# Keys of a chunked recurrence turned as half blocks into two banks, with its outputs in one bank

## What was changed

The four 128x128 transposes of a chunk's keys become eight transposes of 64 rows each, the upper rows into bank 6 and the lower rows into bank 7, and one copy gathers both. The increments move from bank 6 to bank 5. The outputs of chunks 0 to 4 all go to bank 4, with a wait for the copy of the chunk before, and those of chunk 5 to bank 6. The banks of the two early mixer tiles are swapped, with one wait more.

```diff
 def out_banks(b, s):
-    return (4, 5) if early(b, s) and s == 1 else (6, 7)
+    return (4, 5) if early(b, s) and s == 0 else (6, 7)
+def out_bank(c):
+    return 6 if c == NT - 1 else 4
...
-                            nc.scalar.copy(kTs[:, c % 2, :], ps(7)).then_inc(kt_copied, 1)
+                            nc.scalar.copy(kTs[:, c % 2, :].rearrange("p (a h n) -> p h a n", h=2, n=64),
+                                           bank[3][:, :].rearrange("p (h a n) -> p h a n", h=2, n=64)[:, :, 0:PAIRS, :]
+                                           ).then_inc(kt_copied, 1)
...
-                            nc.scalar.copy(xn[:, c - 1, :], ps(4 + (c - 1) % 2)[:, 0:D]).then_inc(x_copied, 1)
+                            nc.scalar.copy(xn[:, c - 1, :], ps(out_bank(c - 1))[:, 0:D]).then_inc(x_copied, 1)
...
-                    state = ps(6)[:, 0:PAIRS * 2 * HD].rearrange("p (a n) -> p a n", a=PAIRS)
+                    state = ps(5)[:, 0:PAIRS * 2 * HD].rearrange("p (a n) -> p a n", a=PAIRS)
...
+                def turn_half(h, dst, src):
+                    own = slice(64 * h, 64 * h + 64)
+                    return nc.tensor.transpose(dst, src[own], ident[own, own])
                 def turn_k(c):
                     if c >= 1:
                         pe.wait_ge(kt_copied, upto(it, NT - 1, c))
                     for p in range(PAIRS):
-                        mm = nc.tensor.transpose(ps(7)[:, p * P:(p + 1) * P], k[:, p, c * P:(c + 1) * P], ident[:, :])
+                        for h in range(2):
+                            mm = turn_half(h, ps(6 + h)[:, p * 64:(p + 1) * 64], k[:, p, c * P:(c + 1) * P])
                     mm.then_inc(kt_done, 1)
...
-                            mm = nc.tensor.matmul(ps(6)[64 * h:64 * h + 64, at],
+                            mm = nc.tensor.matmul(ps(5)[64 * h:64 * h + 64, at],
...
-                    if c >= 2:
-                        pe.wait_ge(x_copied, upto(it, NT, c - 1))
+                    if 1 <= c < NT - 1:
+                        pe.wait_ge(x_copied, upto(it, NT, c))
...
-                                nc.tensor.matmul(ps(4 + c % 2)[own, h * HD:(h + 2) * HD],
+                                nc.tensor.matmul(ps(out_bank(c))[own, h * HD:(h + 2) * HD],
...
                         pe.wait_ge(s_sum, B * (NT - 2))
+                        pe.wait_ge(x_copied, B * NT - 1)
                         experts_out(0, 0)
```

More of the change, by code:

```diff
@@ L692, in _ @@
                 act.wait_ge(y_done, upto(it, NT, NT))
-                nc.scalar.copy(xn[:, NT - 1, :], ps(4 + (NT - 1) % 2)[:, 0:D]).then_inc(x_copied, 1)
+                nc.scalar.copy(xn[:, NT - 1, :], ps(out_bank(NT - 1))[:, 0:D]).then_inc(x_copied, 1)
                 with act.If(is_steep > 0):
@@ L1301, in outputs @@
                         for own in halves_of:
-                            mm = nc.tensor.matmul(ps(4 + c % 2)[own, h * HD:(h + 1) * HD],
+                            mm = nc.tensor.matmul(ps(out_bank(c))[own, h * HD:(h + 1) * HD],
                                                   Am[:, c % 2, slot(h) // P, own], V[:, c, h * HD:(h + 1) * HD],
@@ L1363, in expert_scores @@
                     piece(1, 0, 512, True).then_inc(s_done, 1)
-                def turn_half(h, dst, src):
-                    own = slice(64 * h, 64 * h + 64)
-                    return nc.tensor.transpose(dst, src[own], ident[own, own])
                 def turn_probs(m, r):
```

## The computation

```python
def _attn_ref(q, k, v, f_logit):
    B, H, S, D = q.shape                  # 4, 8, 768, 48
    f = 1.0 / (1.0 + np.exp(-f_logit))
    state = np.zeros((B, H, D, D))
    for t in range(S):
        state = f[:, :, t, :, None] * state + np.einsum('bhd,bhe->bhde', k[:, :, t], v[:, :, t])
        y[:, :, t] = np.einsum('bhd,bhde->bhe', q[:, :, t], state)
    return y

def _moe_ref(x, w_gate, wq, wk, wv, wo):
    # routing weights w of the 2 best of 4 experts per token
    for e in range(E):
        a = softmax(causal(scale * (x @ wq[e]) @ (x @ wk[e]).T))
        out += w_e * (a @ (x @ wv[e]) @ wo[e])
    return out

def _moe2_ref(x, w_theta, w_tok_r, w_tok_i, w_ch):
    theta = x @ w_theta
    y = w_tok_r @ (x * cos(theta)) + w_tok_i @ (x * sin(theta))
    u = x + y
    return u + np.maximum(u @ w_ch, 0.0)
```

## The kernel as it stood

| | us |
|---|---|
| time, median of 3 runs | 583.1 (581.16 to 584.33) |
| the profiled execution's own time | 581.34 |
| its span | 579.6 |
| TensorE matmuls busy | 546.9 (94%) |
| VectorE busy | 372.5 (64%) |
| ScalarE busy | 299.0 (52%) |
| transposes of the keys (L1269), 80, busy | 13.1 |
| half-block transposes of the probabilities (L1367), 672, busy | 30.6 |
| granted TensorE clock | 0.999 |

### Profiler output for the unedited kernel

One profiled execution on the slowest core, in us unless ns is written; L12 is line 12 of the kernel. 1 busy time (PEld: TensorE's weight loads), 2 busy tenths in 40 slices (PEclk: granted clock), 3 DMA queues, 4 the chain that ended last, 5 costly groups with the idle time before them and its releaser, 6 DMA issues.

```text
span 579.6 us, 13946 instructions
## 1 busy us (share of the span) xinstructions
PE 546.9 (94%) x5916; PEld 510.6 (88%) x5916; DVE 372.5 (64%) x672; ACT 299.0 (52%) x599; POOL 131.6 (23%) x88
## 2 busy tenths in 40 slices
PE   0999989999999999999999899999999999999997
PEld 0789878998788997888988799999999999999997
DVE  2987888678887687764768677555346534463324
ACT  5769687665867548723568655224232433133311
POOL 2013054045510025200032248112211212023100
PEclk9999999999999999999999999999999999999999
DMA  8938012062210430002600000010000100010002
GB/s 287 340 120 300 1 39 74 3 231 79 76 30 2 155 148 1 2 2 68 262 2 2 2 0 1 2 55 28 2 0 28 55 0 1 14 68 2 2 0 83
DMA packets 17969, 37.24 MB, mean 64 GB/s; under 512 B 2160, under 2 KB 10608, under 8 KB 17392
## 3 DMA queue, kind: packets, MB, share of 16 engines
q1 hardware_dynamic: 17904, 36.32, 18.1%
HBM read 31.46 MB, written 4.72 MB: 62 GB/s over the span
## 4 chain that ended last, share of the span: by engine, by line
PE 78%; ACT 8%; DVE 7%; issue 2%; DMA 2%; SPq 1%; POOL 0%; DVEq 0%; ACTq 0%; POOLq 0%
PE bank L1204 18%; PE bank L1205 18%; PE bank L1206 18%; ACT prob L709 5%; PE bank L1341 4%; PE bank L1222 3%; PE bank L1302 3%; PE bank L1408 3%; PE bank L1298 2%; PE bank L1367 2%; PE bank L1283 2%; PE bank L1269 2%; ACT probT L750 2%; DMA OT<-w_theta 1%; PE bank L1502 1%
## 5 line engine op out<-in xcount | busy, mean ns | idle before, releaser
L1204 PE MATMUL bank<-z_h,wt_h 128*128 128x384 f32 x288 | 97.7, 339 | 1.5 <-DVE z_l L927 1.5
L1205 PE MATMUL bank<-z_l,wt_h 128*128 128x384 f32 x288 | 97.4, 338 | 0.0
L1206 PE MATMUL bank<-z_h,wt_l 128*128 128x384 f32 x288 | 96.5, 335 | 0.0
L709 ACT ACTIVATE prob<-bank,nmax 128x384 f32<-128x384 f32 (+5 forms) x96 | 60.3, 638 | 20.2 <-DVE nmax L1086 20.2
L513 POOL TENSOR_TENSOR trig<-trig,x 128x768 f32<-128x768 f32 x18 | 33.5, 1862 | 152.0 <-ACT trig L623 92.6
L1086 DVE TENSOR_REDUCE nmax<-bank 128x1 f32<-128x384 f32 (+5 forms) x96 | 54.9, 616 | 9.9 <-PE bank L1347 5.2
L942 DVE TENSOR_SCALAR turns<-bank 128x384 int32<-128x384 f32 x22 | 12.2, 556 | 73.0 <-PE bank L1206 73.0
L1204 PEld LDWEIGHTS bank<-z_h,wt_h 128*128 128x128 f32 x288 | 54.0, 188 | 2.2 <-issue 1.9
L1205 PEld LDWEIGHTS bank<-z_l,wt_h 128*128 128x128 f32 x288 | 54.1, 188 | 0.0
L1206 PEld LDWEIGHTS bank<-z_h,wt_l 128*128 128x128 f32 x288 | 54.0, 188 | 0.0
L818 ACT CAST uT_h<-bank 128x384 fp32r<-128x384 f32 x24 | 11.5, 479 | 81.0 <-PE bank L1502 81.0
(11 more groups left out here) (177 smaller groups left out, 1405.4 us busy)
## 6 DMA issues: line engine op xcount, KB each, us to landing
V<-v SPq DMA_DIRECT2D x4, 1152.0 KB, 10.8
gate<-fT SPq DMA_DIRECT2D x12, 384.0 KB, 3.2
q<-qT SPq DMA_DIRECT2D x12, 384.0 KB, 6.1
k<-kT SPq DMA_DIRECT2D x12, 384.0 KB, 7.0
wt_raw<-w_tok SPq DMA_DIRECT2D x6, 768.0 KB, 9.7
out<-x SPq DMA_DIRECT2D x24, 192.0 KB, 1.9
gate<-fT SPq DMA_DIRECT2D x3, 512.0 KB, 5.6
q<-qT SPq DMA_DIRECT2D x3, 512.0 KB, 9.3
```

Source lines behind the costliest of these rows:

```text
L709: nc.scalar.activation(prob[:, m % 2, r, at], bank[r][:, at], ACT.Exp, bias=nmax[:, m, k:k + 1], accum_out=den[:, m // 2, which, e:e + 1]) ...
L1204: nc.tensor.matmul(o, a_h, b_h, start=start, stop=False)
L1205: nc.tensor.matmul(o, a_h, b_l, start=False, stop=False)
L1206: return nc.tensor.matmul(o, a_l, b_h, start=False, stop=stop)
```

## On the chip

Run time went down by 0.62%.

| | before | after |
|---|---|---|
| time, median (runs) | 582.03 us (5) | 578.2 us (5) |
| lowest to highest | 581.12 to 584.33 | 577.51 to 579.2 |
| ratio, 95% interval | | 0.9938 (0.9923 to 0.9952) |
| span of the profiled execution | 579.6 | 575.8 |

What follows compares the result with a forecast made beforehand. The prediction took TensorE to bound the kernel where the change acts, in the recurrence. Gains of 2.7 us in batches 1 to 3 and 0.4 us in batch 0 gave 583.1 - 3.1 = 580.0 us, range 578.3 to 582.0.

Steps and rivals of the forecast that it cites:

- 0.23 us less for each turn: Turn of a chunk's keys on TensorE: eight half blocks hold it 0.29 us, four whole transposes 0.52, so 0.23 us less.
- The first turn of a batch is hidden: First of a batch's turns: shortening it gains nothing, since the outputs behind it wait 0.41 us for the masked scores.
- In batches 1 to 3 the other four count: Recurrence of batches 1 to 3: the four turns after the first each gain in full, 12 x 0.23 = 2.7 us.
- In batch 0, 0.4 us in all: Batch 0: second turn hidden too, the wait for the outputs' copy allows some 0.2 us; with the last turn, 0.4.
- Elsewhere the single output bank costs nothing: Outside batch 0: the outputs' copy ends at 186.70, 1.6 us before the outputs that must wait for it, so no cost.
- The way to a slower kernel, 590.9 us: Turns: half blocks do not overlap and follow at 0.13 us; 15 turns cost 0.52 us more each, 7.8 us; slower 4%.

## Afterwards

### Why the prediction was right, and where its terms were off

The change turns the keys of each chunk of the recurrence as eight 64-row blocks instead of four 128x128 transposes. The forecast was 580.0 us with a range of 578.3 to 582.0, a gain of 3.1 us; the medians are 582.03 and 578.2 us, and the ratio 0.9938 (0.9923 to 0.9952) is a gain of 3.6 us. The way and the mechanism were right. The median lies 0.1 us below the range that was given, and the ratio applied to the 583.1 us it started from gives 579.5, within it. That the sum came so near is in part luck: twelve turns at the measured 0.35 us would be 4.2 us and not the 2.7 of the forecast, later waits took 0.6 us of that back, and the 0.4 us forecast for batch 0 never came.

**The main cause.** On TensorE, which bounds the recurrence of batches 1 to 3, a middle chunk fell from 3.87 to 3.52 us. With the whole transposes alone put back, all bank moves kept, the chunk took 3.87 us again and the kernel 582.44 us (ratio 1.0002). All of the gain is the form of the turn.

**The term "0.23 us less for each turn" was too small: it is 0.35.** It had two errors and an omission. The whole transposes follow at 0.11 us, not 0.13: with eight of them in a turn instead of four it grew by 0.44 us. The half blocks cost 0.030 us each, not 0.036: with sixteen instead of eight it grew by 0.24. So the blocks save 0.20 us, less than forecast. Both prices had been taken from a group's busy time. The 0.66 us of the whole transposes hold a longer first step, 0.165 us; and the 42 half blocks in 1.70 us are two runs, of 28 and 14, with 0.19 us between them. What was left out is the change of form. TensorE pays about 0.15 us when the form of the block that it holds changes, 0.10 ahead of the next group and 0.05 in that group's first step. Scores and half blocks share a form (64 rows by 128 columns) and scores and whole transposes do not, so the change saves one such passage a chunk, and 0.20 and 0.15 make the 0.35. With the same half blocks put behind the increments, which makes two more passages a chunk, a chunk took 3.82 us and the kernel 580.64 (ratio 0.9973, against 0.9938): over half of the gain gone with the work unchanged, a part of it, some 0.4 us, by a collision of VectorE and GpSimd in batch 0 that is told below.

**"The first turn of a batch is hidden" held.** The forecast took it that the outputs behind that turn wait for the masked scores anyway. TensorE's wait for them grew from 0.15 to 0.50 us in batches 2 and 3 and from 0.41 to 0.57 in batch 1. From a batch's mark (the thirteenth transpose of its outputs) to the first increments of the next only 0.08, 0.01 and 0.05 us were gained.

**"In batches 1 to 3 the other four count" held, with something lost.** From the first increments to the mark the gain was 1.21, 1.06 and 1.33 us, where four times 0.35 would be 1.40. In batches 1 and 2 the copy of the second turn ended late, behind gate work on ScalarE, and the next turn waited for it: that chunk became 0.28 and 0.14 us shorter, and 0.40 in batch 3, where the copy was in time. The last outputs, which wait for a chain over VectorE, waited 0.28 us in each, instead of 0.23 or 0.24.

**"In batch 0, 0.4 us in all" fell: it was nothing.** Its mark stands at 44.97 us in both traces. The step that failed was to take the wait for the outputs' copy as the only limit there. The copy did cause a wait of 0.72 us on TensorE, but with the copy moved forward and that wait gone, the stretch stayed as long (20.31 against 20.30 us). VectorE decided: scans, scalings and masks stand close on it from 25.5 to 37.3 us, then it stands idle 1.5 us, reading a flag into a register, before it masks the last chunk; it does all this within 0.06 us of the times before the change. With the flag read moved behind the last state update, the last outputs of batch 0 came 0.75 us earlier. That gain was given back within 5 us: behind the last outputs VectorE clamps the next batch's gates while GpSimd runs a subtraction, and the two delay each other. With that subtraction held until the clamps were done, the way from the last outputs to the mark was 4.14 us, against 4.65 without the hold and 3.65 with the change alone. So this collision took half of the gain and the flag read in its new place the other half. The kernel took 578.15 us, and 577.75 with the hold.

**"Elsewhere the single output bank costs nothing" held.** With whole transposes and the new banks the kernel is as fast as before, and outside batch 0 no wait for that copy is listed.

**The way to a slower kernel, 590.9 us, did not come.** It asked that the half blocks follow one by one at the whole ones' distance; they start in pairs, 0.006 us apart within a pair, and the pairs 0.06 apart. Issued as four upper ones and then four lower ones they still mostly paired, in five steps, and the kernel took 578.96 us. That a pair is one block of the upper and one of the lower rows is likely but not shown. Both row halves into one bank was not tried.

**What was left to take.** With the flag read later as above, the increments computed before the last chunk's scores, and the state updated before its mask, the kernel took 575.39 us, ratio to before 0.9888 (0.9872 to 0.9904): the last outputs no longer wait for the state, in any batch.

### What to carry to other kernels

Where small matmuls stand back to back, price a change by the distance between starts over a whole chunk, the groups before and after included; a group's own busy time misses most of what it costs to change the form of the block that TensorE holds, and a price per block that is taken from a long group holds that group's breaks. Put groups of the same form, in rows and in columns, next to each other. Where a stage is made shorter on one engine, look for the batch in which another engine is busy without a break: the gain ends there, and it is the order of that engine's work that has to be changed.

### What the runs showed of the hardware

- When the form of the block that TensorE holds changes (64 rows by 128 columns, 128 by 128, 128 by 64), the next group starts 0.10 us later, and this is not listed as idle time: distances of 0.99 and 1.10 us behind the same scores, 0.052 and 0.152 us behind the last increment. The first step inside the new group is 0.035 to 0.06 us longer; half blocks that had waited for a copy show this too, without a change of form (0.11 us in the turn at 103.71). Increments into whole transposes pay it too, with all 128 rows in both.
- Blocks on row halves start in pairs even when the program does not alternate the halves: the starts of four upper and then four lower blocks fell into five steps of 0.06 us. The Trainium skill, in "TensorE: Matmul & The Clock Gate", Part 3, lets only weight loads be pulled ahead and has matmuls start strictly in order; by that rule, with pairs only across the halves, seven steps would be seen. The trace does not agree, unless two blocks of one half can share a step; no run here tells which block a record belongs to.
- A clamp on VectorE (an elementwise maximum over 128x768 values) that took 0.61 us took 2.20 to 2.23 us when a subtraction of 1.82 us on GpSimd ran beside it; four clamps took 3.79 to 3.82 us instead of 2.20 in the profiles of six of the twelve kernels. Ordered apart, they took 2.21 us. The Trainium skill, in "SBUF — State Buffer", Who interferes with whom, describes a port pair that the two engines share and that one holds for its whole instruction; the trace agrees, as the clamp that started at 42.47 ended behind the subtraction that started at 42.46. With the change alone the last clamp started 0.10 us before the subtraction and took 0.61 us, so a small shift elsewhere can bring this in or take it away.
- VectorE's read of one value into a register ahead of the last mask left it idle 1.54 us in batch 0; with the read moved away the mask started 0.75 us sooner.
